# Second layer of the expert slots: four passes over the high half before the wait for the low half, and the first transposes one pass sooner

**Trace summary.** The page is one execution under the profiler, slowest core; times in us unless marked ns, Lnnn a source line. Parts: engine busy times, 40 slices in busy tenths (PEclk is TensorE's granted clock), DMA queues, the critical chain, the costliest instruction groups (busy, mean ns, idle before and its releaser), DMA issues.

```text
span 474.8 us, 9940 instructions
## 1 busy us (share of the span) xinstructions
PE 430.8 (91%) x3732; PEld 356.8 (75%) x3732; DVE 290.2 (61%) x681; ACT 219.1 (46%) x327; POOL 53.2 (11%) x70
## 2 busy tenths in 40 slices
PE   2766799999899999999999699999999999999991
PEld 2554698798798988989777477777777877777770
DVE  3567766775686767867695575225722393747951
ACT  2346486635346264462572183225522463738730
POOL 0000000000100101002002111112111111101010
PEclk9989799999999999999999999999999999999996
DMA  8999643599990722802721498112921174765610
GB/s 287 348 312 380 245 129 91 187 408 403 355 346 4 285 114 82 318 0 68 258 95 47 140 401 324 44 44 74 301 90 44 37 250 180 213 216 175 220 30 12
DMA packets 25027, 89.74 MB, mean 189 GB/s; under 512 B 3294, under 2 KB 3422, under 8 KB 24992
## 3 DMA queue, kind: packets, MB, share of 16 engines
q1 hardware_dynamic: 19344, 73.23, 42.5%
q0 software_dynamic: 5360, 16.04, 10.3%
q10 hardware_dynamic: 288, 0.02, 0.0%
HBM read 57.70 MB, written 32.62 MB: 190 GB/s over the span
## 4 chain that ended last, share of the span: by engine, by line
PE 68%; DMA 12%; DVE 10%; issue 5%; ACT 2%; POOL 0%; POOLq 0%; SPq 0%; DVEq 0%; ACTq 0%
PE PS L633 18%; PE PS L616 17%; PE PS L458 11%; PE PS L525 9%; PE PS L508 4%; PE PS L624 3%; DMA RAW<-wmix 2%; DMA XR<-expert_rows 2%; PE PS L601 2%; DVE EL L1151 2%; DMA VV<-tiles 1%; DMA QK<-tiles 1%; DMA FL<-AB 1%; DMA STC<-ST 1%; PE PS L546 1%
## 5 line engine op out<-in xcount | busy, mean ns | idle before, releaser
L1151 DVE TENSOR_TENSOR EL<-ERAW,EH 128x1024 fp32r<-128x1024 f32 x56 | 66.5, 1218 | 2.6 <-ACT EH L825 2.6
L825 ACT ACTIVATE EH<-ERAW 128x1024 fp32r<-128x1024 f32 x56 | 57.7, 1056 | 16.1 <-PE PS L633 8.8
L1227 DVE TENSOR_TENSOR HL<-PS,HH 128x512 fp32r<-128x512 f32 x32 | 22.0, 690 | 63.2 <-ACT HH L839 63.2
L458 PE MATMUL PS<-XHI,WHI 128*128 128x256 f32 x192 | 56.0, 292 | 0.0
L458 PE MATMUL PS<-XLO,WHI 128*128 128x256 f32 x192 | 54.5, 284 | 0.0
L458 PE MATMUL PS<-XHI,WLO 128*128 128x256 f32 x192 | 54.5, 284 | 0.0
L616 PE MATMUL PS<-EH,XSH 128*128 128x512 f32 x128 | 52.1, 407 | 1.4 <-DVE XSL L1157 1.4
L633 PE MATMUL PS<-EH,HH 128*128 128x512 f32 x120 | 51.0, 425 | 1.5 <-DVE EL L1151 0.6
L616 PE MATMUL PS<-EL,XSH 128*128 128x512 f32 x128 | 50.7, 396 | 0.0
L616 PE MATMUL PS<-EH,XSL 128*128 128x512 f32 x128 | 50.6, 395 | 0.0
L633 PE MATMUL PS<-EH,HL 128*128 128x512 f32 x120 | 47.3, 394 | 0.0
(11 more groups left out here) (161 smaller groups left out, 823.1 us busy)
## 6 DMA issues: line engine op xcount, KB each, us to landing
ERAW<-wexp SPq DMA_DIRECT2D x56, 512.0 KB, 6.0
expert_rows<-ZR SPq DMA_DIRECT2D x6, 4112.0 KB, 16.4
QK<-tiles SPq DMA_DIRECT2D x12, 768.0 KB, 6.6
VV<-tiles SPq DMA_DIRECT2D x12, 520.0 KB, 6.4
RAW<-wmix POOLq DMA_DIRECT2D x10, 512.0 KB, 5.5
XR<-expert_rows POOLq DMA_DIRECT2D x17, 257.0 KB
WGB<-wrows SPq DMA_DIRECT2D x9, 256.0 KB, 5.2
CO<-consts SPq DMA_DIRECT2D x1, 340.0 KB, 4.8
```

Source lines behind the costliest of these rows:

```text
L458: last = nc.tensor.matmul(PS[q % 2][:, half * 256:half * 256 + 256], w[:, c:c + P], x[:, k, :], start=n == 0, stop=n == 11)
L825: nc.scalar.activation(expert_part(EH1, EH2, w, c), ERAW[c][:], ACT.Copy).then_inc(ehi_done, 1)
L1151: nc.vector.tensor_tensor(expert_part(EL1, EL2, w, c), ERAW[c][:], expert_part(EH1, EH2, w, c).bitcast(F32), ALU.subtract).then_inc(elo_do ...
L1227: nc.vector.tensor_tensor(HL[:, 4 * part:4 * part + 4, :].rearrange("p k n -> p (k n)"), PS[2 + part][:, :], HH[:, 4 * part:4 * part + 4, ...
```

**Old kernel.**

| what | us |
|---|---|
| median of 3 runs (lowest, highest) | 476.53 (474.53, 476.73) |
| span of the profiled execution | 474.8 |
| PE busy | 430.8 (91%) |
| DVE busy, ACT busy, PEld busy | 290.2, 219.1, 356.8 |
| passes of each of the three kinds in line 633 | x120, so 15 slots of 8 |
| PE idle until the row fetch (XR), first slot and second slot | 0.57 and 0.61 |
| boundary of two slots: last pass of one starts, first of the next | 374.22, 374.45 |

**Reference program.**

```python
h = np.maximum(x[b, s] @ w1[e], 0.0)      # 512 -> 1024
out[b, s] = p[e] * (h @ w2[e])            # 1024 -> 512
```

**Change tried.** In the loop of slots the four transposes of the first relu half stand after five instead of six passes of the second first-layer group. The second layer begins with the four passes over HH of its first two blocks, after a wait for HH, and waits for HL only then; the two passes over HL follow. In the first slot the passes over HL (`y_lo`) stand ahead of the loads of the slot table on PE instead of behind them, and the table's loads carry bounds on all engines that read it.

```diff
-            n = [eng.value_load(RT[0:1, e:e + 1]) for e in range(NE)]
+            n = [eng.value_load(RT[0:1, e:e + 1], min_val=0, max_val=NT) for e in range(NE)]
...
             y_hi(range(8, 16))
+            pe.wait_ge(hlo_done, 2)
+            y_lo().then_inc(y_done, 1)
             pe.wait_ge(table_ready, 1)
             n, first = slot_table(pe)
-            pe.wait_ge(hlo_done, 2)
-            y_lo().then_inc(y_done, 1)
             x_slot(1, PS[5])
...
-                h_passes(w, 1, range(6))
+                h_passes(w, 1, range(5))
                 h_transposed(0, s)
-                h_passes(w, 1, range(6, 12)).then_inc(h_done, 1)
+                h_passes(w, 1, range(5, 12)).then_inc(h_done, 1)
                 pe.wait_ge(elo_done, N2 * e + 6)
+                pe.wait_ge(hhi_done, 2 * s + 1)
+                pe.wait_ge(out_ready, s + 1)
+                y_passes(w, (0, 1, 3, 4))
                 pe.wait_ge(hlo_done, 2 * s + 1)
-                pe.wait_ge(out_ready, s + 1)
-                y_passes(w, range(6))
+                y_passes(w, (2, 5))
                 h_transposed(1, s)
```

**Predicted.** PE was taken to bound the kernel where the change acts. 13 x 0.3 + 0.88 = 4.8 us gained, with a little taken off for weight splits, gave 472.0 us, range 470.5 to 474.8 us.

**After the run.** The kernel now needs 0.97% less time.

The changed kernel takes 471.2 us (469.83 to 475.65, 20 runs) against 476.48 us (472.5 to 481.55, 20 runs); the ratio is 0.9903, with a 95% interval of 0.9884 to 0.9921. That is 4.6 us faster (0.0097 x 476.48), between 3.8 and 5.5 us. The ratio is estimated from the single runs and is not the quotient of the two medians, which stand 5.3 us apart.

What follows compares the result with a forecast made beforehand.

Steps and rivals of the forecast that it cites:

- What releases TensorE: Wait for HL before the second layer: the subtraction writing HL ends at 367.81, just before the next pass at 367.91, releasing PE.
- 0.3 us per slot: Hole before the second layer in an ordinary slot: 0.23 us plus 0.08 us for the later second pass, about 0.3 us.
- 0.88 us in the late slot: One slot where HL stood behind a weight split on DVE: hole of 0.88 us, to be covered by four passes.
- 13 x 0.3 + 0.88 = 4.8 us in all, with a little taken off: Gain over the loop's slots, first slot not counted; a little off since earlier slots may meet weight splits on DVE.
- The earlier transposes: Loop's first relu transposes: HL comes a pass sooner, so with four passes ahead the wait should be over.
- the move of the low passes counts for nothing: Slot before the loop: moving the low passes, about 1 us of issue time, ends at a row fetch and gains nothing.
- the bounds should be hidden there: Slot before the loop: bounds on the table's loads should be hidden too, at no cost.
- The rival that the extra wait breaks the stream: Second layer: extra wait and split pass order each break PE's stream, 15 x 0.3 us more, 481 us; slower given 0.04.

**Why the prediction was right, and where it was off.**

The cause of the gain, stated outright: in each of the 15 loop slots TensorE used to wait for the low half of the relu rows before the second layer, and four passes that need only the high half now stand in that place. The step into the second layer fell from 0.46 to 0.24 us and the pass behind it from 0.31 to 0.23 us, so an ordinary slot fell from 12.79 to 12.49 us. With the loop put back to its old form and the rest of the change kept, slots stayed at 12.80 us and the kernel took 477.41 us, no faster than before (476.17 us beside it).

- **What releases TensorE.** The prediction said that the subtraction on VectorE that writes the low half, ending 0.1 us before the first pass of the second layer, sets the hole. This holds: with only the first transposes moved one pass ahead, the subtraction ended one pass sooner and the step fell to 0.23 us, with the wait still in its old place.
- **0.3 us per slot.** Right: 0.27 to 0.30 us in 12 of the slots, of which 0.07 to 0.08 us is the later second pass. That part stayed when the low half came just in time (slot of 12.56 us), and went only when the wait was over well before (12.49 us).
- **0.88 us in the late slot**, where a weight split stood ahead of the subtraction on VectorE: its 1.03 us between passes became 0.23 us, and the slot went from 13.36 to 12.48 us, 0.88 us less.
- **13 x 0.3 + 0.88 = 4.8 us in all, with a little taken off.** From the second row transposes to the last ones the trace shows 4.5 us less (179.63 to 175.10), 0.88 us of it in the late slot and 0.27 to 0.30 us in each of 12 others. The last of these 14 slots gave only 0.15 us (12.78 to 12.63): in the changed kernel the row transposes that it begins with are followed by the next pass after 0.50 us instead of 0.36, for a cause that was not looked for. None of the 12 gave less because of a weight split, which is what the 0.3 us taken off stood for.
- **The earlier transposes** were counted only as help. With them put back and the four passes kept, the slots took 12.48 us and the kernel 472.07 us; beside the four passes they have no measurable part (the median is 0.9 us above the changed kernel's 471.20 us, within the noise).
- **The wrong step: "the move of the low passes counts for nothing" and "the bounds should be hidden there".** The prediction put both at nothing, and they cost time in the trace. With the low passes put back behind them, the eight table loads with bounds held TensorE for 3.4 us, where those without took 1.2 us. In the changed kernel they ended 0.57 us after the row fetch had landed (266.40 to 266.97). In the four traces with the bounds and the move and without filler passes, the loop's row transposes start 4.75 to 4.79 us behind the last high pass, although the fetch landed anywhere from 4.05 to 4.69 us behind it: the loads and not the fetch set that time. With the low passes moved ahead, the idle time before the row transposes is one stretch of 2.5 us, behind which the granted clock is at 1.2 GHz for 3.4 us and eight of the next passes start 0.42 us apart instead of 0.23. The first loop slot went from 12.49 to 13.11 us, although the hole of 0.3 us and the 0.6 us wait for the next row fetch are gone from it. Filler passes in the idle stretch kept the clock at 2.4 GHz and brought the slot to 12.56 us, which shows the cause. The move by itself is not a loss: with the bounds kept and the low passes put back, the kernel took 473.77 us, 2.6 us more. No kernel was run with the move and without the bounds, so what the bounds alone cost in total stays open. The rows used for the prediction ended at the row fetch and never asked what state TensorE would be in when it came.
- **The rival that the extra wait breaks the stream.** It failed: the idle time before the second layer's passes is 0.0 in the page of the profile of the changed kernel, and the step over the wait behind the fourth pass is 0.23 us.

In sum: 4.5 us won in slots 2 to 15, 0.6 us lost in the first slot, and 0.7 us lost between the last high pass and the row transposes (4.05 to 4.77 us), 3.2 us net in the pair of traces. The timed runs say 4.6 us, 3.8 to 5.5. That the forecast of 4.5 us (472.0) lies so near is in part luck: the mechanism and the price per slot were right, but the 1.3 us lost at the start of the loop stood in the sum as nothing. The 1.4 us between trace and timed runs is not explained. The kernel with the first-slot part alone was 2.6 us longer than before in its trace but only 0.5 us in the timed runs (ratio 0.9975 to 1.0047); its profiled execution was the slowest of its ten, and the clock stayed low for 6.8 us instead of 3.4. So what the start of the loop costs changes from one execution to the next, and the one profiled execution of the kernel before may have had a luckier start of the loop than most; it was profiled only once, and this stays open.

**What to carry to other kernels.**

Where an operand is split in a high and a low half, put the passes that need only the half that is ready first, and wait for the late half in the middle of the group: it costs no pass more, and it covers any lateness of the late half that is shorter than the passes put in front (four passes, 0.93 us, here). Read holes in a pipelined engine from start to start, with the slower pass behind the halt; the idle column shows only part of them. When work is moved ahead of a wait, look at the idle stretch that it leaves behind, since it may bring the clock down for the work after it. And look at what a register load costs before giving it bounds on the engine that sets the pace.

**What the runs showed of the hardware.**

- **A late operand costs more than its lateness.** After a halt the second pass starts 0.31 us behind the first instead of 0.23. When the operand came only 0.11 us before its pass, the pass itself was on time, but its weight load started 0.04 us ahead of it instead of 0.23, and the second pass came after 0.30 us.
- **The clock falls behind an idle stretch of 2.5 us in this kernel, but not always at the same point nor for the same time.** Five kernels have an idle stretch of 2.49 to 3.28 us here, and all show the lower level behind it. In two it had fallen by the end of the stretch (with only the transposes sooner, the row transposes already took 1.11 us instead of 0.65). In three, the changed kernel among them, it fell 1.0 to 2.3 us after the end, behind the four transposes and within or behind another 1.41 us of idle time. It lasted 3.4 us in three and 6.8 us in two. The kernel before, with 0.99 us and 0.57 us idle and then the same transposes and 1.41 us, and the one with filler passes keep 1.00. The 512-column passes start 0.42 to 0.43 us apart at the lower level and 0.23 us at the upper.
- **Bounds on a register load are not free.** Eight loads with bounds held TensorE for 3.4 us and VectorE's next instruction for 4.2 us; without bounds it was 1.2 and 1.9 us. The profile counts 9988 instructions instead of 9940: 48 more, two for each of the 24 loads on three engines.
